# Attention output computed with features on the partitions, in a decay attention and mixture-of-experts kernel

## The edit

The operands of both output products change sides. `old_outputs` holds the state as weights and streams the decayed q; `outputs` holds v and streams the masked scores. The output then stands in PSUM with features on the partitions, and one ScalarE copy brings it to `x_T`, from which the logits are taken. TensorE transposes `x_T` back to tokens on the partitions one tile later than it transposed before, and ScalarE's copy from that result multiplies by the gate on its way to `x_sb`, which is then stored. The gate's three VectorE operations stand ahead of the next tile's mask in VectorE's order. On the host, heads h and h + 4 are paired where 2p and 2p + 1 were.

```diff
         psO, psX = bank[:, 4:6, 0:PAIRS * D], bank[:, 6, :]
+        psO_T = psO.rearrange("p a (g t) -> p a g t", t=P)
...
-            def x_out(t):
+            def x_t(t):
                 act.wait_ge(o_done, t + 1)
-                ge(act, x_stored[t % UN], 16 * (t // UN))
-                ge(act, xt_done, t - UN + 1)
-                act.copy(x_sb[:, t % UN].rearrange("p (q a d) -> p a q d", a=2, d=D),
-                         psO.rearrange("p a (q d) -> p a q d", d=D)).then_inc(x_ready, 1)
-            def x_t(t):
-                act.wait_ge(xt_done, t + 1)
                 ge(act, logits_done, t - 1)
-                act.copy(x_T[:, t % 2].rearrange("p k t -> p (k t)"), psX).then_inc(xT_ready, 1)
+                ge(act, xt_done, t - 1)
+                act.copy(x_T[:, t % 2].rearrange("p (a g) t -> p a (g t)", a=2), psO).then_inc(xT_ready, 1)
...
-            def gate_x(t):
+            def gated_x(t):
+                act.wait_ge(xt_done, t + 1)
                 act.wait_ge(gate_ready, 2 * t + 2)
-                act.mul(x_sb[:, t % UN, :], x_sb[:, t % UN, :], gate[:, 1, t:t + 1]).then_inc(gated, 1)
+                ge(act, x_stored[t % UN], 16 * (t // UN))
+                act.mul(x_sb[:, t % UN, :], psX, gate[:, 1, t:t + 1]).then_inc(gated, 1)
             for t in range(NT):
-                if t:
-                    x_t(t - 1)
                 if t > 1:
                     exps(t - 2)
-                if t > 2:
-                    gate_x(t - 3)
-                x_out(t)
-            x_t(NT - 1)
+                    gated_x(t - 2)
+                x_t(t)
             exps(NT - 2)
-            gate_x(NT - 3)
+            gated_x(NT - 2)
             exps(NT - 1)
-            gate_x(NT - 2)
-            gate_x(NT - 1)
+            gated_x(NT - 1)
...
             for t in range(NT):
+                if t > 1:
+                    gates(t - 2)
                 if t + 1 < NT:
                     masked(t + 1)
-                if t > 1:
-                    gates(t - 2)
...
             def old_outputs(t):
-                ge(pe, x_ready, t)
+                ge(pe, xT_ready, t)
...
                     for a, rows64 in halves:
-                        pe.matmul(psO[:, a, p * D:(p + 1) * D], q_dec[rows64, t % 2, p, :], state[rows64, t % B, p, :],
-                                  start=p == 0, stop=False, skip_group_check=True)
+                        g, half = divmod(p, 2)
+                        pe.matmul(psO_T[halves[half][1], a, g], state[rows64, t % B, p, :], q_dec[rows64, t % 2, p, :],
+                                  start=g == 0, stop=False, skip_group_check=True)
             def outputs(t):
                 if t < B:
-                    ge(pe, x_ready, t)
+                    ge(pe, xT_ready, t)
...
-                    for half, cols64 in halves:
-                        i = pe.matmul(psO[cols64, a, p * D:(p + 1) * D], s_m[:, t % 2, h, cols64],
-                                      kv_in[:, t % UN, 1, h * D:(h + 1) * D],
-                                      start=t < B and p == 0, stop=True, skip_group_check=True)
+                    g, half = divmod(p, 2)
+                    i = pe.matmul(psO_T[halves[half][1], a, g], kv_in[:, t % UN, 1, h * D:(h + 1) * D],
+                                  s_m[:, t % 2, h, :], start=t < B and g == 0, stop=True, skip_group_check=True)
...
             def x_transposes(t):
-                pe.wait_ge(x_ready, t + 1)
-                ge(pe, xT_ready, t)
+                pe.wait_ge(xT_ready, t + 1)
+                ge(pe, gated, t)
                 for i in range(KT):
-                    j = pe.transpose(psX[:, i * P:(i + 1) * P], x_sb[:, t % UN, i * P:(i + 1) * P], ident[:])
+                    j = pe.transpose(psX[:, i * P:(i + 1) * P], x_T[:, t % 2, i, :], ident[:])
...
             for t in range(NT):
-                if t:
-                    x_transposes(t - 1)
+                if t > 1:
+                    x_transposes(t - 2)
...
+            x_transposes(NT - 2)
+            gate_logits(NT - 1)
             x_transposes(NT - 1)
-            gate_logits(NT - 1)
```

More of the change, by code:

```diff
@@ L221, in decay_attention_moe_kernel @@
         o_done = sem("o_done")
-        x_ready = sem("x_ready")
         kdec_ready = sem("kdec_ready")
@@ L1443, in by_feature @@
     def by_feature(a):
-        return a.reshape(b, pairs, 2, ch, P, d).transpose(3, 0, 2, 5, 1, 4).reshape(ch * b, P, 1, pairs * P)
+        return a.reshape(b, 2, pairs, ch, P, d).transpose(3, 0, 1, 5, 2, 4).reshape(ch * b, P, 1, pairs * P)
     def by_token(a):
-        return a.reshape(b, pairs, 2, ch, P, d).transpose(3, 0, 4, 2, 1, 5).reshape(ch * b, P, 1, h * d)
+        return a.reshape(b, h, ch, P, d).transpose(2, 0, 3, 1, 4).reshape(ch * b, P, 1, h * d)
     lam = inputs["lam"]
@@ L1452 @@
         "kv": _np.concatenate([by_token(inputs["k"]), by_token(inputs["v"])], 2).reshape(ch * b, P, -1),
-        "lam_all": _np.broadcast_to(lam.reshape(pairs, 2).T.reshape(1, h), (P, h)),
-        "lam_pair": _np.repeat(lam.reshape(pairs, 2).T, d, axis=0),
+        "lam_all": _np.broadcast_to(lam.reshape(1, h), (P, h)),
+        "lam_pair": _np.repeat(lam.reshape(2, pairs), d, axis=0),
         "w_gate": inputs["moe_w_gate"].reshape(kt, P, experts).transpose(1, 0, 2).reshape(P, -1),
```

## The computation

```python
# q, k, v: (2, 8, 768, 64); block of 64 rows
intra = einsum('bhic,bhjc->bhij', qb, kb) * Dmask        # lam ** (i - j), 0 above the diagonal
intra = einsum('bhij,bhjd->bhid', intra, vb)
inter = einsum('bhid,bhde->bhie', qb * lam_pow, kv_state)
out   = intra + inter
kv_state = lam_block * kv_state + einsum('bhsd,bhse->bhde', kb * rev_pow, vb)
# x = out as (1536 tokens, 512)
logits = x @ w_gate;  expert = argmax(logits);  gate = softmax(logits)[expert]
y = gate * (relu(x @ w1[expert]) @ w2[expert])
h = y @ w_in;  result = (h - tanh(h)) @ w_out
```

## Where the time went without the edit

| what | value |
|---|---|
| time, median of 3 runs | 529.34 us (528.69 to 530.26) |
| profiled execution: its own time | 529.97 us |
| profiled execution: span | 528.2 us |
| granted TensorE clock, mean share of full | 0.993 |
| TensorE busy, share of the span | 510.6 us, 97% |
| VectorE, ScalarE, GpSimd busy | 361.3, 263.4, 317.9 us |
| DMA, mean over the span | 122 GB/s |
| TensorE busy from 25 to 55 us, granted clock | 5.00 of each 5.00 us, 1.00 |
| TensorE busy from 55 to 60, from 60 to 65 us | 4.74, 4.06 us of 5.00 |

### One profiled run, no edit

One profiled execution on the slowest core, in us unless ns is written; L12 is line 12 of the kernel. 1 busy time (PEld: TensorE's weight loads), 2 busy tenths in 40 slices (PEclk: granted clock), 3 DMA queues, 4 the chain that ended last, 5 costly groups with the idle time before them and its releaser, 6 DMA issues.

```text
span 528.2 us, 11152 instructions
## 1 busy us (share of the span) xinstructions
PE 510.6 (97%) x4001; PEld 455.4 (86%) x4002; DVE 361.3 (68%) x546; ACT 263.4 (50%) x486; POOL 317.9 (60%) x261
## 2 busy tenths in 40 slices
PE   5999989999999999999999999999999999999994
PEld 4899889999999999999888888888888888888883
DVE  7455555744544536455499999979987766997781
ACT  1344526765666656666455554545443444443431
POOL 4866147645545455455589898968754454865543
PEclk9999989999999999999999999999999999999998
DMA  8787548767777777784530000001100000100002
GB/s 312 279 282 262 190 138 259 244 201 238 201 232 237 192 235 215 218 237 143 193 129 0 2 1 1 0 1 40 40 2 0 1 0 1 60 22 1 0 1 79
DMA packets 32411, 64.57 MB, mean 122 GB/s; under 512 B 3696, under 2 KB 7792, under 8 KB 32368
## 3 DMA queue, kind: packets, MB, share of 16 engines
q1 hardware_dynamic: 30448, 57.71, 34.4%
q0 software_dynamic: 1920, 6.29, 3.5%
HBM read 57.69 MB, written 6.29 MB: 121 GB/s over the span
## 4 chain that ended last, share of the span: by engine, by line
PE 92%; DMA 2%; DVE 1%; POOL 1%; ACT 1%; issue 1%; SPq 0%; ACTq 0%
PE bank L325 27%; PE bank L327 27%; PE bank L326 27%; PE bank L1186 3%; PE bank L1161 2%; PE bank L1172 2%; PE bank L1207 1%; DMA qk_in<-in_qk_t_dram 1%; PE bank L352 1%; DMA x_sorted<-token_rows,tokid 1%; PE bank L1198 1%; PE bank L1214 1%; POOL w_l L626 0%; PE bank L1276 0%; PE bank L1371 0%
## 5 line engine op out<-in xcount | busy, mean ns | idle before, releaser
L626 POOL TENSOR_TENSOR w_l<-wst,w_h 128x512 fp32r<-128x512 f32 x64 | 86.9, 1359 | 78.9 <-ACT w_h L747 78.8
L675 POOL TENSOR_SCALAR big<-h_sq 128x512 uint8<-128x512 f32 x48 | 80.4, 1674 | 35.8 <-ACT h_sq L833 35.5
L689 POOL TENSOR_TENSOR g_l<-g,g_h 128x512 fp32r<-128x512 f32 x46 | 60.8, 1322 | 43.6 <-ACT g_h L843 43.6
L325 PE MATMUL bank<-wo_h,g_h 128*128 128x512 f32 x192 | 75.5, 393 | 0.1
L327 PE MATMUL bank<-wo_l,g_h 128*128 128x512 f32 x192 | 75.2, 391 | 0.0
L326 PE MATMUL bank<-wo_h,g_l 128*128 128x512 f32 x192 | 74.6, 389 | 0.0
L327 PE MATMUL bank<-x_l,win_h 128*128 128x512 f32 x188 | 74.3, 395 | 0.0
L325 PE MATMUL bank<-x_h,win_h 128*128 128x512 f32 x188 | 73.9, 393 | 0.0
L326 PE MATMUL bank<-x_h,win_l 128*128 128x512 f32 x188 | 73.7, 392 | 0.0
L325 PE MATMUL bank<-xs_h,w_h 128*128 (+1 forms) x256 | 70.8, 277 | 0.8 <-DVE xs_l L1055 0.8
L325 PE MATMUL bank<-h_h,w_h 128*128 128x232 f32 x256 | 70.3, 275 | 0.0
(11 more groups left out here) (153 smaller groups left out, 1109.0 us busy)
## 6 DMA issues: line engine op xcount, KB each, us to landing
wst<-in_w_dram SPq DMA_DIRECT2D x128, 256.0 KB, 2.9
qk_in<-in_qk_t_dram SPq DMA_DIRECT2D x12, 512.0 KB, 5.8
kv_in<-in_kv_dram SPq DMA_DIRECT2D x12, 512.0 KB, 4.7
win<-in_w_in_dram SPq DMA_DIRECT2D x8, 512.0 KB, 4.6
wo<-in_w_out_dram SPq DMA_DIRECT2D x8, 512.0 KB, 7.5
token_rows<-x_sb SPq DMA_DIRECT2D x12, 256.0 KB, 4.4
x_sorted<-token_rows,tokid POOLq DMA_INDIRECT x12, 4.1
out_dram<-rows,tokid POOLq DMA_INDIRECT x12, 3.1
```

The lines of the kernel that those rows point to most:

```text
L325: pe.matmul(dst, lh, rh, start=start, stop=False, skip_group_check=True)
L626: pool.tensor_tensor(w2_l[:, j % STG], wst2[:, j % STG], w2_h[:, j % 2].bitcast(F32), ALU.subtract).then_inc(w2l_ready, 1)
L675: pool.tensor_scalar(big[:, f % 2], h_sq[:, f % 2], T * T, None, ALU.is_ge).then_inc(big_ready, 1)
L689: pool.tensor_tensor(g_l[:, f % 2], g[:, f % 2], g_h[:, f % 2].bitcast(F32), ALU.subtract).then_inc(gl_ready, 1)
```

## Forecast, written ahead of the run

TensorE was taken to pace the attention stage between 8 and 62 us. Terms +2.0 - 0.5 - 0.9 + 0 = +0.6 on 529.34 gave 529.9, lowered to 529.6 us for the faster case; range 525.6 to 532.0.

## On the chip

Change in run time: -0.62%.

The changed kernel took 526.73 us (median of 14 runs, 524.79 to 528.75) against 529.44 us before (14 runs, 528.69 to 533.09): ratio 0.9938, 95% interval 0.9924 to 0.9951, so 0.6% faster. The profiled execution took 527.13 us, with a span of 525.4 us. TensorE has 3809 matmul records where it had 4001.

A forecast was written before the change was run, and what follows sets the result against it.

The forecast's parts named there:

- the likeliest case: Whole kernel: time within 0.3% of before, chance 0.43.
- The product on the old state: Attention stage, `old_outputs` per tile: from 0.84 to 1.0 to 1.09 us, +2.0 us over ten tiles.
- the two-way one: `old_outputs` in the attention stage: streams twice the columns, like the scores, so takes 1.0 to 1.09 us per tile.
- The faster one: `old_outputs` quadrants overlap four ways, 0.54 us, saving 3 us; about 525.5 us with the start; over 0.3% faster: 0.31.
- the slower one: `old_outputs` takes 1.09 us, outputs save nothing, loads delay the start, tail loses 0.5: 532.3 us; over 0.3% slower: 0.26.
- its sum: Whole kernel: +2.0 - 0.5 - 0.9 + 0 = +0.6 us, giving 529.9 us.
- The other output product: Attention stage, `outputs` per tile: from 1.08 to 1.0 to 1.09 us, about 0.5 us saved in all.
- The start: After tile 0: the copy's wait (0.59) and the transposes (0.66) leave the path; 0.9 of 1.25 us saved.
- The tail: End of attention stage: about 0.5 us less up to the last outputs, 0.5 us lost by the last transposes; cancels.

The follow-up runs named there:

- the one that combined three edits: Changed kernel with last tile's transposes behind the first placement products, fill matmuls at the start, and 12 fill matmuls for 20 ahead of gathered rows: 524.46 us.

## Afterwards

### Why the forecast missed

The forecast was 529.6 us, no change; the kernel took 526.7, 0.6% less. The time lies in the range of 525.6 to 532.0 that was given, but the likeliest case was on the wrong side.

**The product on the old state was mis-sized, and that is the main cause.** The forecast reasoned that it would stream 128 columns like the scores and so take the scores' time, 1.0 to 1.09 us, 2.0 us more over ten tiles. It took 0.60 us where it had taken 0.84, 2.4 us less over ten tiles; with this product's operands alone exchanged in the old kernel it took 0.60 too, and the tile's period fell from 4.53 to 4.29 us. The term was wrong by 4.4 us, more than the whole miss. The scores overlap two ways, by row halves; this product uses both row and column halves and overlaps four ways. Measured alone, a matmul of 128 columns took 223 ns on the full array, 120 with row halves alternating, 61 over four quadrants, and 218 when it stayed on one quadrant. The forecast named this case and its price (0.54 us, 3 us saved) but took the two-way one as likelier, and gave no reason for it beyond the equal number of streamed columns. The order of the matmuls hardly matters: with neighbours that shared a quadrant they still took 0.62 us. The Trainium skill, on the page "TensorEngine Tiling (Array Packing)", section "Tiling Modes", lists 64 by 64 as four tiles that run independently; the 61 against 223 ns agree, with 3.7 of 4.

**The range didn't hold the forecast's own cases.** The faster one was put at 525.5 us, without the 0.5 us that the other product gives back, so 524.9 with it, and the slower one at 532.3; the range of 525.6 to 532.0 holds neither. That the measured time lies inside it says little for the sum: the per-tile term was wrong by 4.4 us, and the forecast had moved from its sum only 0.3 us towards the faster case.

**What the product was before was understood.** The forecast put the old 0.84 us down to weights 128 wide. That held: alone, 64 by 128 weights with 64 columns streamed took 118 ns, with 128 columns 120.

**The other output product** was put at 0 to 0.08 us less per tile; it fell from 1.08 to 1.02 us, 0.7 us over twelve tiles against a forecast of 0.5.

**The start** was put at 0.9 of 1.25 us. The scores of tile 3 came 0.57 us earlier (17.06 against 17.63), and 0.33 in a second profile of the new kernel. The next limit is GpSimd's decay of k for tile 1, which ends at 15.7 us: with fill matmuls that brought the scores of tile 2 forward by 0.83 us, those of tile 3 came only 0.04 us earlier.

**The tail** was put at half a microsecond won up to the last outputs and half lost behind them. From the start of the last tile but one's outputs to the start of the last one's, 3.46 us became 2.63, of which 0.30 belongs to the products, so 0.5 was won. From the last outputs to the second placement product 3.9 us became 4.4, so 0.5 was lost; where the half-clock stretch fell there, 5.4. Both sizes were right. With the last transposes moved behind the first placement products, and three fill matmuls there left out, the kernel took 524.55 us against 526.48 on the same chip; in the profiles the second placement product came 1.34 us sooner after the last logits, and about half of that is the fill.

**The sum by what was measured:** -2.4 (old state), -0.7 (other product), -0.6 (start; -0.3 in the second profile), 0 (tail), together -3.7 us, against -2.7 in the medians. The difference between the kernels lies wholly ahead of the first expert product: from there to the end the old kernel's profile has 449.7 us, the new one's two have 449.4 and 449.6. They reach it at 78.53, and at 75.93 and 73.50 us, so two profiles of the same kernel differ by 2.4 us. Two disturbances are visible. A half-clock stretch cost about a microsecond in the old kernel's profile, where it made the fill matmuls ahead of the gathered rows longer (6.20 us, 4.57 at full clock), and about as much in the new one's first, where it fell on the placement products; the second has none before its end. And TensorE waited in the stage for nothing that the profiles show: 0.57 us in the old one, 1.01 in the new one's first, none in the second. Taking both off the old profile leaves, as an estimate, 3.3 to 3.7 us between it and the undisturbed new one (78.53 less 73.50, less 0.57, less 0.8 to 1.1 for the fill); the sum with that profile's own start is 3.4. Why the medians differ by only 2.7 isn't settled.

**The new layout does more than make quadrants.** Splitting the old product by token halves, with the layout left alone, brought it to 0.62 us as well, yet the kernel took 531.1 us against 529.7. It has 160 more matmul records, and its chain holds 3.15 us of waits for nothing that the profile shows. The changed kernel has 192 records fewer than the old one, which the forecast did not weigh. Whether the number of records makes the waits isn't shown.

### What to carry to other kernels

For a product with small sides, find the rate of its own tile shape instead of borrowing that of a neighbour with the same number of columns: 64 by 64 weights spread over both halves of rows and columns got through nearly four times as many matmuls in the same time as the full array (61 against 223 ns each), while 64 by 128 weights took the same time for 64 streamed columns as for 128 (118 and 120 ns). Try first to get the shape by choosing which operand stays: the one kernel that got it by splitting matmuls had the same fast product and was 1.4 us slower as a whole than the kernel it was made from. When work is deferred off a chain, check what it queues ahead of at the end of the stage: moving four transposes behind the first placement products, with three fill matmuls left out, was worth 1.9 us. And look where a stretch at half clock fell before two single profiles are compared.

### What the runs showed of the hardware

- Four-way overlap reaches across program order: with neighbours in the same quadrant sixteen records took 0.62 us, where strictly waiting records would take 1.3 by the isolated 109 ns a record. In three orders of the eight matmuls the starts within a group of four were 3.3 ns apart for each place between them in the program. The page "TensorE: Matmul & The Clock Gate" of the Trainium skill, section "Part 3: Packing small matmuls — row/col tiling", says that matmuls start and end in program order; these starts, in groups of four every 110 ns, don't fit that. Which record started when can't be read from the trace, so this stays an inference.
- A stretch at half clock came at another place from profile to profile: at 70 us in the kernel before, at 61 in the changed one, at 12 in the one that combined three edits, at 253 with fill at the start; a second profile of the changed kernel had none before its last microseconds. It cost about a microsecond on the scores, on the placement products and on the 20 fill matmuls ahead of the gathered rows. That is the size of the effects studied here.
